# Attention values of two heads in two column groups of TensorE, with row sums from separately added tiles

**Profile.** How to read it: one execution, slowest core, us unless ns; L and a number is a source line. 1 busy time by engine, 2 the same in 40 slices (tenths; PEclk the granted TensorE clock), 3 DMA queues, 4 the chain that set the end, 5 groups by cost and what they waited for, 6 DMA issues and landing times.

```text
span 681.9 us, 10280 instructions
## 1 busy us (share of the span) xinstructions
PE 654.1 (96%) x3591; PEld 592.5 (87%) x3591; DVE 406.8 (60%) x738; ACT 331.1 (49%) x666; POOL 277.5 (41%) x201
## 2 busy tenths in 40 slices
PE   6789999999999999999999999999899999999998
PEld 2467787778777877889999999998799999999998
DVE  4855878788888788964853534415357378244040
ACT  4557777778686878772452614424121333033030
POOL 7767665666666567000000000599343594000000
PEclk9899999999999999999999999999899999999999
DMA  8352634527160604040000000440000020000000
GB/s 235 89 144 60 149 100 110 139 71 184 25 162 14 149 17 137 6 151 1 0 0 0 0 0 1 139 138 1 1 0 1 1 93 0 24 36 25 35 36 36
DMA packets 30475, 42.84 MB, mean 63 GB/s; under 512 B 15328, under 2 KB 18144, under 8 KB 30432
## 3 DMA queue, kind: packets, MB, share of 16 engines
q1 hardware_dynamic: 30432, 42.28, 22.1%
HBM read 22.61 MB, written 3.15 MB: 38 GB/s over the span
## 4 chain that ended last, share of the span: by engine, by line
PE 79%; DVE 7%; issue 4%; POOL 3%; POOLq 3%; ACT 2%; DMA 1%; DVEq 0%; SPq 0%; ACTq 0%
PE ps_v L1138 8%; PE ps_x L1247 7%; PE ps_x L1248 7%; PE ps_x L1249 7%; PE ps_s L1247 6%; PE ps_s L1249 6%; PE ps_s L1248 6%; PE ps_v L1249 5%; PE ps_v L1247 5%; PE ps_v L1248 5%; PE ps_s L1114 4%; PE ps_x L1090 4%; PE ps_s L1115 4%; DVE halfmax L1476 2%; PE ps_v L1131 2%
## 5 line engine op out<-in xcount | busy, mean ns | idle before, releaser
L1476 DVE TENSOR_REDUCE halfmax<-ps_x 128x1 f32<-128x384 f32 x186 | 101.2, 553 | 46.3 <-PE ps_x L1090 44.4
L642 POOL TENSOR_TENSOR plo<-whole,phi 128x768 fp32r<-128x768 f32 x42 | 76.6, 1824 | 56.0 <-ACT phi L801 54.5
L1090 PE MATMUL ps_x<-k,q 128*128 128x384 f32 (+1 forms) x186 | 89.0, 481 | 6.9 <-DVE halfmax L1476 3.7
L1138 PE MATMUL ps_v<-probs,vones 128*128 128x384 f32 x200 | 79.9, 486 | 0.1
L1114 PE MATMUL ps_s<-q,k 128*128 128x384 f32 x192 | 69.0, 359 | 0.6 <-ACT phi L801 0.6
L514 POOL TENSOR_SCALAR t1h<-stage 128x1536 fp32r<-128x1536 f32 x1 | 1.5, 1473 | 161.0 <-PE ps_x L1249 161.0
L1115 PE MATMUL ps_s<-q,k 97*128 97x384 f32 (+1 forms) x192 | 64.8, 338 | 0.0
L1090 PEld LDWEIGHTS ps_x<-k,q 128*128 128x128 f32 (+1 forms) x186 | 35.5, 191 | 24.9 <-DVE halfmax L1476 8.2
L800 ACT ACTIVATE whole<-ps_s 128x384 f32<-128x384 f32 x84 | 41.7, 496 | 28.3 <-PE ps_s L1115 27.4
L803 ACT ACTIVATE probs<-ps_s 128x384 f32<-128x384 f32 x100 | 43.9, 496 | 19.9 <-PE ps_s L1115 19.4
L1701 DVE TENSOR_TENSOR xt<-xt,ps_x 128x384 f32<-128x384 f32 x16 | 8.9, 554 | 68.4 <-PE ps_x L1249 68.4
(11 more groups left out here) (344 smaller groups left out, 1862.4 us busy)
## 6 DMA issues: line engine op xcount, KB each, us to landing
k<-kh SPq DMA_DIRECT2D x28, 192.0 KB, 3.3
q<-qh SPq DMA_DIRECT2D x28, 192.0 KB, 3.6
qraw<-in_q_t SPq DMA_DIRECT2D x8, 384.0 KB, 4.6
kraw<-in_k_t SPq DMA_DIRECT2D x8, 384.0 KB, 5.2
vones<-in_v SPq DMA_DIRECT2D x16, 192.0 KB, 4.2
stage<-in_w_ch SPq DMA_DIRECT2D x4, 768.0 KB, 5.4
out_t<-xt SPq DMA_DIRECT2D x16, 192.0 KB, 1.9
k<-kl SPq DMA_DIRECT2D x14, 192.0 KB, 3.9
```

The costliest lines, as they stand in the source:

```text
L642: pool.tensor_tensor(plo[k % 2][:, :], whole[k % 2][:, :], f32(phi[k % 2][:, :]), ALU.subtract).then_inc(plo_done, 1)
L1090: pe.matmul(rough_bank(q, n), q1[i][h][r, t * P:(t + 1) * P], k1[i][h][r, half * HALF:(half + 1) * HALF], start=True, stop=True).then_inc( ...
L1138: mm = pe.matmul(dst, vones[i][h][:, c, :], whole_probs(n, cut)[:, cols], start=(c == 0), stop=(c == KC - 1))
L1476: dve.tensor_reduce(halfmax[:, n // 2, n % 2:n % 2 + 1], rough_bank(q, n), AX.X, ALU.max).then_inc(halfmax_ready, 1)
```

**Old kernel.**

| | before |
| --- | --- |
| median of three runs | 685.53 us |
| profiled execution's own time | 683.75 us |
| its span | 681.9 us |
| TensorE matmul busy | 654.1 us (96%) |
| VectorE busy | 406.8 us (60%) |
| ScalarE busy | 331.1 us (49%) |
| GpSimd busy | 277.5 us (41%) |

**Computes.**

```python
# q, k, v: (2, 8, 768, 64) f32; centroids: (8, 16, 64) f32
q_assign = argmax(q_n @ c_n.T, -1); k_assign = argmax(k_n @ c_n.T, -1)   # per head, normalised rows
scores = where(q_assign[:, None] == k_assign[None, :], q @ k.T / 8, -1e9)
attn = exp(scores - rowmax(scores))
attn = attn / (rowsum(attn) + 1e-9)
x = attn @ v                                  # heads joined: (2, 768, 512)
# channel mixer: xk, xr from x and the previous token
x = sigmoid(xr @ w_r) * (relu(xk @ w_k) ** 2 @ w_v)
# token mixer, then channel mixer, each with a residual sum
h = relu(x.T @ w_tok1) @ w_tok2; u = x + h.T
out = u + relu(u @ w_ch1) @ w_ch2
```

**Patch.** The two heads of a pair are interleaved: even slots hold chunks of the first head, odd slots those of the second, which runs three chunks behind, so its last three chunks fall into the next pair's slots 1, 3 and 5. Exponentials are made once for each chunk, in float32, into a ring of six tiles; the split, its second exponential and its GpSimd subtractions are gone. The value products are made at every second slot, for one chunk of each head: plain float32, 64 columns of values each, the first head into partitions 0 to 63 of `ps_v` and the second into 64 to 127. For the row sums GpSimd adds the probability tiles in threes (8 additions a pair, on 128x768), TensorE multiplies the four sums with 32 columns of ones at slot 8 of the next pair, and VectorE keeps the result, takes reciprocals of half as many columns, and multiplies the output once they are spread over the partitions by 8 transfers a pair. The last pair's sums are made by TensorE alone, chunk by chunk. Loads of the two heads are placed at different slots, and the loops over pairs are unrolled on every engine.

The core of the diff:

```diff
+RING = 6
+PART = HALF // 2
+def slots_of(p):
+    if p == 0:
+        return (0, 2, 4) + tuple(range(KC, SLOTS))
+    return tuple(range(SLOTS)) if p < PAIRS else (1, 3, 5)
+ITEMS = [(p, n) for p in range(PAIRS + 1) for n in slots_of(p)]
+def chunk_of(p, n):
+    if n % 2 == 0:
+        return p, 0, n // 2
+    return (p, 1, (n - 7) // 2) if n > KC else (p - 1, 1, 3 + n // 2)
+def members(p, k):
+    return [chunk_of(p, n) + (n,) for n in (2 * k, 2 * k + 1) if (p, n) in ORDER]
...
-            if cut and n % 2 == 0:
-                k = n // 2
...
-                hi, lo = vhi[i][h][:, c // 2, :], vlo[i][h][:, c // 2, :]
-                pe.matmul(dst, hi, phi[k % 2][:, cols], start=(c == 0), stop=False)
-                pe.matmul(dst, hi, plo[k % 2][:, cols], start=False, stop=False)
-                mm = pe.matmul(dst, lo, phi[k % 2][:, cols], start=False, stop=False)
-            else:
...
-                mm = pe.matmul(dst, vones[i][h][:, c, :], whole_probs(n, cut)[:, cols], start=(c == 0), stop=(c == KC - 1))
+        def values(p, k):
+            both = members(p, k)
+            pe.wait_ge(probs_ready, scored(p, both[-1][3]))
...
+            for half in range(2):
+                for pair, h, c, n in both:
+                    mm = pe.matmul(ps_v[h * D:(h + 1) * D, half, 0:HALF], vt[pair % 2][h][:, c, :],
+                                   probs(n)[:, half * HALF:(half + 1) * HALF], start=(c == 0), stop=(c == KC - 1))
...
+        def sums_at_once(p):
+            pe.wait_ge(added, ADDED[p, 1, 1, 1])
...
+            for part in range(2):
+                if p < PAIRS - 2:
+                    pe.wait_ge(halfmax_ready, UNITS * (p + 2) + 12 + part)
+                for a in range(2):
+                    for h in range(2):
+                        for half in range(2):
+                            row, col = (2 * h + half) * G, half * HALF + part * PART
+                            mm = pe.matmul(sums_bank(p, part)[row:row + G, :], ones[:, :],
+                                           partial(p, h, a)[:, col:col + PART], start=(a == 0), stop=(a == 1))
+                mm.then_inc(sums_ready, 1)
...
+            if group_of(p, n):
+                value_site(*group_of(p, n))
...
+            if 1 <= p < PAIRS and n == 8:
+                sums_at_once(p - 1)
...
         def exps(p, n):
-                if cut and n % 2 == 0:
-                    act.activation(whole[n // 2 % 2][:, cols], score, ACT.Exp, scale=SCALE)
-                    op = act.activation(phi[n // 2 % 2][:, cols], score, ACT.Exp, scale=SCALE)
+                if half == 0 and last in READ_BY:
+                    act.wait_ge(added, READ_BY[last])
+                act.activation(probs(n)[:, cols], ps_s[:, (2 * ORDER[p, n] + half) % 3, 0:HALF], ACT.Exp,
+                               scale=SCALE).then_inc(probs_ready, 1)
...
-        def prob_low(p, k):
-            pool.tensor_tensor(plo[k % 2][:, :], whole[k % 2][:, :], f32(phi[k % 2][:, :]), ALU.subtract).then_inc(plo_done, 1)
+        def add(pair, h, a, second):
+            c = 3 * a + 2 * second
+            to, new = partial(pair, h, a), probs(item_of(pair, h, c)[1])
+            pool.wait_ge(probs_ready, scored(*item_of(pair, h, c + (0 if second else 1))))
+            if second:
+                pool.wait_ge(added, ADDED[pair, h, a, 0])
+                pool.tensor_tensor(to[:, :], to[:, :], new[:, :], ALU.add).then_inc(added, 1)
+            else:
...
+                pool.tensor_tensor(to[:, :], new[:, :], probs(item_of(pair, h, c + 1)[1])[:, :], ALU.add).then_inc(added, 1)
...
+                query_mask(q, 0)
+                key_low(q, 1 - j)
+                query_low(q, 1 - j)
+                add(p, 0, 0, 0)
+                add(p - 1, 1, 1, 0)
+                add(p, 0, 0, 1)
+                query_mask(q, 1)
+                add(p - 1, 1, 1, 1)
+                if p + 2 < PAIRS:
+                    key_high(p + 2, j, (p + 2) // 2)
+            add(p, 0, 1, 0)
+            add(p, 1, 0, 0)
+            if p + 2 < PAIRS:
+                query_high(p + 2, j)
+            add(p, 0, 1, 1)
+            add(p, 1, 0, 1)
...
-            dve.reciprocal(sums[i][:, cols], sums[i][:, cols]).then_inc(recip_done, 1)
-            op = dve.tensor_tensor(x, x, sums[i][:, cols], ALU.mult)
+        def keep_sums(p, part):
+            dve.tensor_scalar(to, sums_bank(p, part), 1e-9, None, ALU.add).then_inc(sums_kept, 1)
+        def reciprocal(p, n):
+            cols = sums_of(p)[:, n * P:(n + 1) * P]
+            dve.reciprocal(cols, cols).then_inc(recip_done, 1)
+        def divide(p, half):
+            dve.wait_ge(brc_in, 128 * (p + 1))
+            op = dve.tensor_tensor(x, x, brc[:, half * HALF:(half + 1) * HALF], ALU.mult)
...
+        def broadcast(p):
+            for h in range(2):
+                for half in range(2):
+                    row = (2 * h + half) * G
+                    for to in (h * D, h * D + G):
+                        sp.dma_start(brc[to:to + G, half * HALF:(half + 1) * HALF],
+                                     sums_of(p)[row:row + G, :]).then_inc(brc_in, 16)
```

**Estimate beforehand.** The prediction took TensorE to bound the pairs, with 3 to 4.5 us of its work saved in each. Of that, 3.2 us a pair for eight pairs, 25 us, off the time before gave 660 us, range 647 to 677.

**After the run.** Slower: a run takes 1.9% more time than it did.

The changed kernel took 699.9 us (median of four runs, 697.52 to 700.79); the kernel before, run beside it, 686.71 us. The ratio is 1.0188 with a 95% interval of 1.0149 to 1.0226: slower beyond the noise, though the interval leaves open whether by 2% or more. The profiled execution took 700.79 us, its span is 698.9 us, and its mean granted clock is 0.976 where the one before has 0.995.

The account below looks back on a forecast made before the run.

Parts of the forecast that it names:

- The term of the pairs: Over the eight pairs: each gets 3.2 us shorter, 25 us in all.
- TensorE sets the pace: In the pairs: the chain of waits runs mostly through TensorE's products, one pair taking 31.4 us before the change.
- A shared value product at about 0.7 us: In a pair's value products: two heads' chunks run side by side, twelve shared products make 8.4 us, so 5.9 us go.
- Row sums at 1.4 to 3.1 us a pair: On TensorE in each pair: the row sums bring back 16 small products in four rounds, 1.4 to 3.1 us.
- 3 to 4.5 us saved on TensorE a pair: TensorE's work in each pair: cheaper value products less the added row sums save some 3 to 4.5 us.
- That 3.2 us come out: In each pair: of TensorE's saving of 3 to 4.5 us, 3.2 us shorten the pair.
- GpSimd's additions, which the prediction blamed: In each pair: eight additions, 14.6 us, bring GpSimd near the pair's length; TensorE waits for the last at slot 8.
- The other side that was named: In the pairs: late GpSimd additions and ScalarE's held ring stretch each to 32 us or more, about 692 us; slower 0.08.

**Why the prediction was wrong.**

**The main cause.** From slot 4 of the last pair to the channel mixer the kernel takes 41.5 us instead of 17.1, +24.4 us, against 9.6 us that it had gained until there. Half of it, 12 us, is a queue held up: GpSimd's cuts of the channel mixer's weights and its additions hold the tiles that VectorE makes for it (3.8 us instead of 0.55), ScalarE's fixed order waits for these tiles before the next exponentials, TensorE waits for the exponentials 4.80 and 2.94 us, and the granted clock is then 0.50, the 1.2 GHz level, for 5 us and more each time. Two edits at opposite ends of the chain show it: with ScalarE's tiles moved later the stage took 29.25 us (the kernel 691.21 instead of 699.9), with GpSimd's subtractions left out 29.6 (689.55). The other half is TensorE's own work at the end: the second head runs three chunks late, so three slots with one head alone stand at the end (7.5 us), and the last pair makes its sums chunk by chunk. With the later tiles, and the last pair's row sums made for the last chunk of each head alone, the stage took 25.3 us; with the later tiles and without the end slots 20.9. How much of that work comes out of the time depends on what feeds the next stage. On top of the later tiles, leaving the end slots out shortened the stage by 8.3 us and the time by 2.8 (691.21 to 688.45 us), as TensorE then waited 6.01 us for the channel mixer's first gate and ran at a granted clock of 0.56 behind it; on top of GpSimd's missing subtractions, with the tiles at early slots, it shortened the stage by 9.3 us and the time by 9.5 (689.55 to 680.07 us), to 0.9916 [0.9885, 0.9946] of the time before. Whether GpSimd's work or the late place of the tiles made that difference is not shown.

A page states the first link. The Trainium skill, "SBUF — State Buffer", section "SBUF: two separate sides", says that a VectorE operation with two SBUF inputs and a GpSimd operation that reads SBUF hold a shared pair of ports one at a time, each for its whole instruction. The trace agrees: the two-input subtraction ended 0.4 us after GpSimd's and was 3.80 us long instead of 0.55, while the row maxima, read from PSUM, took 0.551 us each, 0.553 before.

**The step that failed.** The prediction took 3.2 us a pair for all eight pairs, 25 us. That carried the balance of a middle pair over to the last one. From its slot 3 on the last pair has no rough products, but the mixing tiles, the cuts of the weights and, with this change, three slots more and sums of its own; the rows that it was worked out from ended at 255 us of 681.9, before the end of the last pair. A term for the join was missing, and it was worth 24.4 us. The term of the pairs was too large as well: of a middle pair 1.4 us came out instead of 3.2, and up to slot 4 of the last pair the kernel had gained 9.6 us in all, where eight pairs at 3.2 us make 25.

**What held in the middle pairs, and what did not.**
- TensorE sets the pace: yes, 27.47 us busy of 29.98.
- A shared value product at about 0.7 us: 0.72. The Trainium skill, "TensorE: Matmul & The Clock Gate", Part 3 "Packing small matmuls — row/col tiling", says that small products in different column groups run at once; the trace agrees, with starts 0.01 us apart.
- Row sums at 1.4 to 3.1 us a pair: 1.48 to 1.51.
- 3 to 4.5 us saved on TensorE a pair: 3.2 (30.68 to 27.47).
- That 3.2 us come out: no, 1.4 over five pairs. TensorE's time without a product rose from 0.8 to 2.5 us, in waits for VectorE and ScalarE steps of the choice of clusters. GpSimd's additions, which the prediction blamed, make 0.6 us of it: with nearly all of each addition left out the pair took 29.37 us instead of 29.98. Whose order keeps the rest in was not tried.

**The first pair** gained nothing: it took 2.4 us longer, although three slots of the late head are missing there. TensorE stood for 3.97 us in it (shown next), and the granted clock over 14 to 60 us is 0.85, 0.96 before; what each cost was not tried apart.

**The other side that was named,** GpSimd late with its additions and the ring of six holding ScalarE, for 692 us, occurs once, in the first pair. The timeline of the changed kernel:

```profile
45.09 0.87 ACT L883 ACTIVATE probs<-ps_s 128x384 f32<-128x384 f32 x2 [4.57 <-POOL acc L731]
...
46.85 0.99 ACT L872 ACTIVATE q<-ps_s 1x384 fp32r<-1x384 f32 x2
...
47.43 0.41 PE L1194 MATMUL ps_s<-q,k 128*128 128x384 f32 x1 [3.97 <-issue]
```

ScalarE waited 4.57 us for a tile to come free, then took up the row maxima at 46.85 us, and TensorE's next scores, which the program makes wait for these, began at 47.43 after 3.97 us of nothing. In the middle pairs little of the kind is seen. The chain of waits does run over GpSimd from 210.86 to 236.56 us, up to the round of row sums at slot 8, but TensorE stood only 0.2 us for the last addition, and from 180 to 255 us ScalarE waited 0.5 us for a tile. A pair takes 30.0 us, not 32.

**Open.** The kernel before has the same hold at the same place (tiles of 3.36 and 3.62 us), yet ScalarE waits there only 1.6 us in all for the mixing tiles and TensorE none. What in the new order makes the difference was not isolated. Candidates are the second head's skew, VectorE's two divisions just before the held tile (3.92 us, from 252.21 us), and the two additions between GpSimd's cuts. The additions are part of it at most: with nearly all of each left out the stage still took 35.3 us, with a wait of TensorE of 3.9 us.

**What to carry to other kernels.**

A saving in each turn of a loop is not to be multiplied by all turns: cost the first and the last on their own, above all where the next stage's preparation runs beside the last turn, and give a skew of k steps its k steps at the end. Before a slow helper engine's work is put beside another's, follow who waits in a fixed order behind it: here a 3.6 us cut on GpSimd reached TensorE over VectorE and ScalarE. And taking work from TensorE at the end of a stage pays only as far as the chain that feeds the next stage is early as well.

**What the runs showed of the hardware.**

- A wait of TensorE cost more than its length: after it had stood for 4.80 us, and again for 2.94 us, the granted clock was 0.50 for 5 us and more. With the waits gone the stage's products, as many, took 28.35 us instead of 33.76. Not every wait did this: behind 2.66 us for the first gate the clock fell to 0.51, behind 2.58 us at the same place, in the kernel with the later tiles, it stayed at 1.00.
- Going between shared 64-column products and full ones has a price of its own: the first shared product starts 0.27 us after the last full one (183.61 to 183.88 us), where the kernel before has 0.17 (203.16 to 203.33), and the first score product behind them is followed by the next only after 0.27 us (185.32 to 185.59 us), where its like follow at 0.18.
- A plain copy on GpSimd (128x1536) holds VectorE's two-input operation as an addition does: with the subtractions left out, `mixed` took 1.63 and 1.50 us beside copies of 1.75 and 1.78 us, 1.64 and 1.98 us beside additions of 1.81 and 1.83, and 0.52 to 0.62 us beside neither.
